# Channel attention and two MLPs: layer by layer, with seven block products for each up product

### What is the reference?

```python
# q, k, v: 6080 x 256 (one batch); w_in 256 x 2048, w_out 2048 x 256 in both layers
qn = q / (np.linalg.norm(q, axis=1, keepdims=True) + 1e-06)    # over the tokens
kn = k / (np.linalg.norm(k, axis=1, keepdims=True) + 1e-06)
s = kn.transpose(0, 2, 1) @ qn / tau                           # 256 x 256
s = s - s.max(-1, keepdims=True)
a = np.exp(s)
a /= a.sum(-1, keepdims=True) + 1e-09
x = v @ a
# layer 1
h = x @ w_in1
g = np.maximum(h, 0.0) ** 2
x = g @ w_out1
# layer 2
h = x @ w_in2
g = h * np.clip(h + 3.0, 0.0, 6.0) / 6.0
out = g @ w_out2
```

### What was edited?

Layer 1 now runs over all tokens and writes its result to a tensor yT in HBM; layer 2 then reads it back. The tokens go in six pairs of tiles (512 + 512, the last 480 + 480) for each layer, and the hidden columns in eight steps of 256, so there are 96 steps. In a step the up product is a product of 2 x 2 blocks, done as seven block products (Strassen's method in Winograd's form): sums and differences of the weight blocks (seven forms, once for each layer, on VectorE) and of the token blocks (seven forms for each pair, on VectorE) are split into hi and lo, and every block product is three matmuls. Two partial sums stay in banks that go on accumulating, so ScalarE copies them out in between (snap1, snap5, snap2), and VectorE adds the copies (add11, add22, add12) before the gates. The down products stay eight for a step. The steps are written out one after another; before, eight pairs of phases were a loop. The product aw is made of plain fp32 matmuls (16 of 512 columns) in place of 48 split ones, into eight banks. The forms of layer 2 replace those of layer 1 in place around the layers' border. GpSimd no longer splits weights.

```diff
+    PAIR = 2 * W
+    PAIRS = -(-TOKENS // PAIR)
+    LAST_HALF = (TOKENS - (PAIRS - 1) * PAIR) // 2
+    STEPS = F // (2 * P)
+    SPANS = 2 * PAIRS
+    N = SPANS * STEPS
...
+    A11, A12, S4, A22, S1, S2, S3, A21 = range(8)
+    B11, B21, T1, T2, T3, B22, T4 = range(7)
+    FORMS = 7
+
+    K11, K22, K12, K21 = range(4)
+    TILE_F = (0, 1, 0, 1)
+    TILE_T = (0, 1, 1, 0)
...
+    WPREP_AT = {42: 0, 43: 1, 45: 2, 47: 3, 48: 4, 50: 5, 51: 6, 53: 7}
...
+        aw_ps = [[bank_x[0], bank_x[1]], [bank_y, bank_z], [sums[0][0], sums[1][0]], [sums[0][1], sums[1][1]]]
...
+            def snap1(n, w):
+                act.wait_ge(u_done[1], n + 1)
+                wait(act, h_ready[K12], n)
+                nc.scalar.activation(snap[:, 0, 0:w], bank_x[n % 2][:, 0:w], ACT.Copy).then_inc(s1_ready, 1)
+
+            def snap5(n, w):
+                act.wait_ge(u_done[3], n + 1)
+                wait(act, h_ready[K22], n)
+                nc.scalar.activation(snap[:, 1, 0:w], bank_y[:, 0:w], ACT.Copy).then_inc(s5_ready, 1)
...
+            def snap2(n, w):
+                act.wait_ge(u_done[4], n + 1)
+                act.wait_ge(h_ready[K11], n + 1)
+                nc.scalar.activation(snap[:, 0, 0:w], bank_x[n % 2][:, 0:w], ACT.Copy).then_inc(s2_ready, 1)
...
+                snap1(n, w)
+                if n > 0:
+                    if n - 1 < HALF_N:
+                        square21(n - 1, w_prev)
+                    round_g(n - 1, K21, w_prev)
+                if second:
+                    relu(n, K11, w)
+                snap5(n, w)
+                round_g(n, K11, w)
+                snap2(n, w)
...
+                if n in WPREP_AT:
+                    round_forms(STEPS + WPREP_AT[n])
+                    round_wo(STEPS + WPREP_AT[n])
+                if g == 0 and s > 0:
+                    take_sums(s - 1, 0)
+                if second:
+                    relu(n, K22, w)
+                    if g == 0 and s > 0:
+                        take_sums(s - 1, 1)
+                    relu(n, K12, w)
+                    if g == 0 and s > 0:
+                        take_sums(s - 1, 2)
+                    relu(n, K21, w)
+                    round_g(n, K22, w)
+                    if g == 0 and s > 0:
+                        take_sums(s - 1, 3)
+                    round_g(n, K12, w)
...
+                nc.vector.tensor_tensor(src[:, S1, :], src[:, A21, :], src[:, A22, :], ALU.add).then_inc(s_ready, 1)
...
+                nc.vector.tensor_tensor(src[:, S3, :], src[:, A11, :], src[:, A21, :], ALU.subtract).then_inc(s_ready, 1)
...
+                nc.vector.tensor_tensor(src[:, S2, :], src[:, S1, :], src[:, A11, :], ALU.subtract).then_inc(s_ready, 1)
...
+                nc.vector.tensor_tensor(src[:, S4, :], src[:, A12, :], src[:, S2, :], ALU.subtract).then_inc(s_ready, 1)
...
+            def add11(n, w):
+                wait(dve, g_ready[K11], n)
+                dve.wait_ge(u_done[2], n + 1)
+                dve.wait_ge(s1_ready, n + 1)
+                nc.vector.tensor_tensor(gate_t[:, K11, 0:w], bank_z[:, 0:w], snap[:, 0, 0:w], ALU.add).then_inc(h_ready[K11], 1)
...
+            X_AT = {0: ((add_x, T1), (add_x, T3)), 1: ((add_x, T2), (rest_x, B11)), 2: ((rest_x, B21), (rest_x, T1)),
+                    3: ((add_x, T4), (rest_x, T2)), 4: ((rest_x, T3), (rest_x, B22)), 5: ((rest_x, T4),)}
...
+                add11(n, w)
+                if n > HALF_N:
+                    rest_g(n - 1, K12, w_prev)
+                gate(n, K11, w)
+                if n > 0:
+                    rest_g(n - 1, K21, w_prev)
...
+                if n in WPREP_AT:
+                    sum_forms(STEPS + WPREP_AT[n])
+                    rest_forms(STEPS + WPREP_AT[n])
+                    rest_wo(STEPS + WPREP_AT[n])
+                add22(n, w)
+                if second:
+                    add12(n, w)
+                    gate(n, K22, w)
+                    gate(n, K12, w)
+                    gate(n, K21, w)
+                    rest_g(n, K22, w)
...
+                    gate(n, K22, w)
+                    add12(n, w)
+                    gate(n, K12, w)
+                    rest_g(n, K22, w)
+                    rest_g(n, K12, w)
...
-                last = None
-                for i, (w_hi, w_lo, a_hi, a_lo, first, final) in enumerate(parts):
-                    if block_wait is not None:
-                        block_wait(i)
-                    nc.tensor.matmul(out, w_hi, a_hi, start=first, stop=False)
-                    nc.tensor.matmul(out, w_hi, a_lo, start=False, stop=False)
-                    last = nc.tensor.matmul(out, w_lo, a_hi, start=False, stop=final)
-                return last
...
+            for b in range(STEPS // 2):
...
+                    for i in range(CB):
+                        last = nc.tensor.matmul(aw_ps[b][m][:, :], eT[:, i, m * P:(m + 1) * P],
+                                                wi1_raw[:, i, b * W:(b + 1) * W], start=(i == 0), stop=(i == CB - 1))
...
+                nc.tensor.matmul(out, a_hi, b_hi, start=first, stop=False, skip_group_check=True)
+                nc.tensor.matmul(out, a_hi, b_lo, start=False, stop=False, skip_group_check=True)
+                return nc.tensor.matmul(out, a_lo, b_hi, start=False, stop=last, skip_group_check=True)
...
+                nc.tensor.matmul(out, w_hi, a_hi, start=first, stop=False)
+                nc.tensor.matmul(out, w_hi, a_lo, start=False, stop=False)
+                ins = nc.tensor.matmul(out, w_lo, a_hi, start=False, stop=final)
+                ins.then_inc(g_used[kk], 1)
...
+            for n in range(N):
+                x = bank_x[n % 2]
+                if n == 0:
+                    pe.wait_ge(aw_staged, 3)
+                wait(pe, gate_ready[K21], n - 1)
+                up(n, x, A11, B11, True, False).then_inc(u_done[1], 1)
+                if n == 0:
+                    pe.wait_ge(aw_staged, 8)
+                wait(pe, h_ready[K11], n)
+                up(n, bank_z, A12, B21, True, True).then_inc(u_done[2], 1)
+                down(n - 1, K11, 0)
+                wait(pe, h_ready[K12], n)
+                up(n, bank_y, S1, T1, True, False).then_inc(u_done[3], 1)
+                down(n - 1, K11, 1)
+                pe.wait_ge(s1_ready, n + 1)
+                up(n, x, S2, T2, False, False).then_inc(u_done[4], 1)
+                down(n - 1, K22, 0)
+                down(n - 1, K22, 1)
+                down(n - 1, K12, 0)
+                pe.wait_ge(s2_ready, n + 1)
+                up(n, x, S3, T3, False, False).then_inc(u_done[5], 1)
+                down(n - 1, K12, 1)
+                pe.wait_ge(s5_ready, n + 1)
+                up(n, bank_y, S4, B22, False, True).then_inc(u_done[6], 1)
+                down(n - 1, K21, 0)
+                pe.wait_ge(h_ready[K22], n + 1)
+                up(n, x, A22, T4, False, True).then_inc(u_done[7], 1)
+                down(n - 1, K21, 1)
+            for kk in (K11, K22, K12, K21):
+                for m in range(CB):
+                    down(N - 1, kk, m)
```

More of the change, by code:

```diff
@@ L38, in channel_attention_mlps, with half, base, transfers @@
     NORM_ROW = 2
[L39 to L54, removed]
-            return 0
[L56 to L88, removed]
+    PAIR = 2 * W
[4 more added lines that the diff above has]
+    N = SPANS * STEPS
+    HALF_N = N // 2
+    A11, A12, S4, A22, S1, S2, S3, A21 = range(8)
[4 more added lines that the diff above has]
+    TILE_T = (0, 1, 1, 0)
+    OUT_ORDER = ((0, 1), (1, 1), (0, 0), (1, 0))
+    STAGES = 3
+    PRE_FORMS = 4
+    WPREP_AT = {42: 0, 43: 1, 45: 2, 47: 3, 48: 4, 50: 5, 51: 6, 53: 7}
+    def half(s):
+        return W if s % PAIRS < PAIRS - 1 else LAST_HALF
+    def base(s):
+        return (s % PAIRS) * PAIR
+    def transfers(c):
+        if c == 0:
+            return 0
+        return 4 if c == KQ_LOADS - 1 else 2
+    def kq_count(c):
+        return 16 * sum(transfers(j) for j in range(c % SLOTS, c + 1, SLOTS))
     ctx = ExitStack()
@@ L129, in channel_attention_mlps @@
+        qinv = work[:, 14 * W + C:15 * W]
+        ssum = work[:, 16 * W:20 * W].rearrange("p (s r c) -> p s r c", s=2, r=GROUP)
+        sum_t = work[:, 16 * W:18 * W].rearrange("p (k n) -> p k n", k=2)
+        wo_raw = work[:, 20 * W:21 * W].rearrange("p (f n) -> p f n", f=2)
+        stage = [work[:, a * W:(a + 2) * W].rearrange("p (j n) -> p j n", j=8) for a in (18, 12, 14)]
+        eT = sb("eT", [P, CB, C])
         ident = sb("ident", [P, P])
@@ L237, in load @@
                 for side, src, whole in ((0, k_rows, k), (1, q_rows, q)):
-                    sp.dma_start(kq[:, side, 0:rows, :], src[:, c * GROUP:c * GROUP + rows, :]).then_inc(done, 16)
+                    sp.dma_start(kq[:, side, 0:rows, :], src[:, c * GROUP:c * GROUP + rows, :]).then_inc(slot_loaded[s], 16)
                     if rows < GROUP:
[L240 to L244, removed]
@@ L271, in _ @@
-            sp.wait_ge(x_ready, CB)
-            load_v(1, W)
```

(223 more changed lines are left out.)

593 lines of the change are left out of this document (255 added, 338 removed).

### Where does the old version spend its time?

One profiled execution on the slowest core, in us unless ns is written; L12 is line 12 of the kernel. 1 busy time (PEld: TensorE's weight loads), 2 busy tenths in 40 slices (PEclk: granted clock), 3 DMA queues, 4 the chain that ended last, 5 costly groups with the idle time before them and its releaser, 6 DMA issues.

```text
span 1127.8 us, 14157 instructions
## 1 busy us (share of the span) xinstructions
PE 1106.0 (98%) x4888; PEld 920.0 (82%) x4888; DVE 587.7 (52%) x886; ACT 498.3 (44%) x882; POOL 57.4 (5%) x56
## 2 busy tenths in 40 slices
PE   7978999999999999999999999999999999999998
PEld 6856888888888888888888888888888888889887
DVE  3676555555555555555555455455455455454454
ACT  4543444444444444444444444444344344344443
POOL 0079300000000000000000000000000000000000
PEclk9978999999999999999999999999999999999999
DMA  7833000000000000000000000000000000000000
GB/s 262 273 115 129 19 1 19 1 19 19 0 19 19 0 19 19 0 19 19 0 19 19 0 19 19 0 19 19 0 19 16 0 19 0 1 18 2 1 19 17
DMA packets 15912, 33.61 MB, mean 30 GB/s; under 512 B 1168, under 2 KB 6928, under 8 KB 15376
## 3 DMA queue, kind: packets, MB, share of 16 engines
q1 hardware_dynamic: 15888, 33.30, 8.9%
HBM read 27.07 MB, written 6.23 MB: 30 GB/s over the span
## 4 chain that ended last, share of the span: by engine, by line
PE 94%; DMA 2%; DVE 2%; SPq 1%; ACT 0%; issue 0%; DVEq 0%; ACTq 0%
PE hid L658 15%; PE hid L660 15%; PE hid L659 15%; PE sumB L658 8%; PE sumB L659 8%; PE sumB L660 8%; PE sumA L658 8%; PE sumA L660 8%; PE sumA L659 8%; DMA slots<-q 2%; PE sumB L634 2%; DVE wo_lo L469 1%; PE sumA L616 0%; DVE work L553 0%; DVE g_lo L561 0%
## 5 line engine op out<-in xcount | busy, mean ns | idle before, releaser
L400 ACT ACTIVATE work<-hid 128x512 f32<-128x512 f32 (+1 forms) x384 | 227.8, 593 | 558.6 <-PE hid L660 558.4
L561 DVE SCALAR_TENSOR_TENSOR g_lo<-work,g_hi 128x512 fp32r<-128x512 f32 (+1 forms) x384 | 266.5, 694 | 3.0 <-ACT g_hi L406 0.6
L555 DVE SCALAR_TENSOR_TENSOR work<-work,hid 128x512 f32<-128x512 f32 (+1 forms) x192 | 130.9, 682 | 248.6 <-ACT work L400 248.6
L553 DVE TENSOR_TENSOR work<-work 128x512 f32<-128x512 f32 (+1 forms) x192 | 136.0, 709 | 234.5 <-ACT work L400 234.5
L406 ACT ACTIVATE g_hi<-work 128x512 fp32r<-128x512 f32 (+1 forms) x384 | 238.2, 620 | 9.9 <-DVE work L553 6.4
L658 PE MATMUL hid<-x_hi,aw_hi 128*128 128x512 f32 (+1 forms) x384 | 149.2, 389 | 0.2 <-DVE x_lo L457 0.2
L660 PE MATMUL hid<-x_hi,aw_lo 128*128 128x512 f32 (+1 forms) x384 | 149.2, 389 | 0.0
L659 PE MATMUL hid<-x_lo,aw_hi 128*128 128x512 f32 (+1 forms) x384 | 149.1, 388 | 0.0
L658 PE MATMUL hid<-y_hi,wi_hi 128*128 128x512 f32 (+1 forms) x384 | 148.8, 387 | 0.1
L660 PE MATMUL hid<-y_hi,wi_lo 128*128 128x512 f32 (+1 forms) x384 | 148.8, 387 | 0.0
L659 PE MATMUL hid<-y_lo,wi_hi 128*128 128x512 f32 (+1 forms) x384 | 148.6, 387 | 0.0
(11 more groups left out here) (91 smaller groups left out, 930.4 us busy)
## 6 DMA issues: line engine op xcount, KB each, us to landing
v_raw<-vT SPq DMA_DIRECT2D x11, 512.0 KB, 3.7
outT<-work SPq DMA_DIRECT2D x11, 512.0 KB, 2.8
slots<-k SPq DMA_DIRECT2D x10, 512.0 KB, 4.3
slots<-q SPq DMA_DIRECT2D x10, 512.0 KB, 6.7
slots<-w_in SPq DMA_DIRECT2D x4, 1024.0 KB, 7.1
slots<-w_out SPq DMA_DIRECT2D x4, 1024.0 KB, 5.7
slots<-k SPq DMA_DIRECT2D x4, 128.0 KB, 2.4
slots<-q SPq DMA_DIRECT2D x4, 128.0 KB, 2.7
```

What stands on the lines that cost most here:

```text
L400: nc.scalar.activation(relu_t[:, f % 2, 0:width], hid[f % HBANKS][:, 0:width], ACT.Relu, bias=(0.0 if layer == 1 else 3.0)).then_inc(relu_ ...
L553: ins = nc.vector.tensor_tensor(dst, r, r, ALU.mult)
L555: ins = nc.vector.scalar_tensor_tensor(out=dst, in0=r, scalar=6.0, in1=hid[f % HBANKS][:, 0:width], op0=ALU.min, op1=ALU.mult)
L561: nc.vector.scalar_tensor_tensor(out=g_lo[:, f % GSLOTS, 0:width], in0=gate_t[:, f % GSLOTS, 0:width], scalar=(1.0 if layer == 1 else 1.0 ...
```

### How fast was the old version?

| | before |
|---|---|
| time, median of 3 runs (lowest to highest) | 1127.97 us (1127.12 to 1130.07) |
| span of the profiled execution | 1127.8 us |
| TensorE (PE) busy | 1106.0 us, 98% |
| VectorE (DVE) busy | 587.7 us, 52% |
| ScalarE (ACT) busy | 498.3 us, 44% |
| GpSimd (POOL) busy | 57.4 us, 5% |
| DMA read from and written to HBM | 27.07 MB and 6.23 MB |
| chain that ended last: PE, DMA, DVE | 94%, 2%, 2% |

### What was predicted before the run?

The prediction took TensorE to bound the kernel and summed 80 us for the start, 965 us for the layers' matmuls and 40 us of returning idle time (11 + 8 + 13 + 8) to 1085 us, with a range of 1066 to 1118 us.

### What happened to the run time?

| | before | after |
|---|---|---|
| time, median | 1127.55 us | 1097.51 us |
| lowest to highest | 1125.27 to 1130.07 us | 1094.43 to 1099.62 us |
| span of the profiled execution | 1127.8 us | 1097.8 us |
| PE busy | 1106.0 us | 1056.4 us |
| DVE busy | 587.7 us | 807.7 us |

The account below looks back on a forecast made before the run.

Parts of the forecast that it names:

- TensorE bounds, and the matmuls removed are worth 64 us: In the layers: TensorE sets the pace; 45 matmuls a step in place of 48 take 965 us, not 1029, saving 64 us.
- The start of the layers at 80 us: Before the layers: aw begins at 65 us, its 16 plain fp32 matmuls take 14 us, so layer 1 could begin at 80 us.
- The 11 us lost in the first two steps: Start of layer 1: TensorE idle time of 11 us in two steps where VectorE also prepares weight forms.
- 8 us at the layers' border: Between the layers: 8 us of TensorE idle time, as a set of forms adds 3 us to each of eight steps.
- 13 us at pair starts and in layer 2: At pair starts and in layer 2: 13 us of TensorE idle time, because the copies come late.
- The end: At the kernel's end: 8 us lost.
- The other side, a chain that doesn't fit in layer 2: Layer 2: copies, adds and gates don't fit under the matmuls; 48 steps of 11.3 us or more, about 1140 us; slower, chance 0.10.

### Why was the prediction right on the whole, and where it was wrong?

The balance of the traces. The matmuls are counted from one start to the next: 0.2267 us for 512 columns (442 in 100.19 us of the kernel after), 0.2167 us for 480 (278 in 60.24 us near its end) and 0.203 us for 448 (18 in 3.65 us near the end of the kernel before). In the third column no weights are prepared inside the steps.

| us | before | after | weights in the steps left out |
|---|---|---|---|
| span | 1127.8 | 1097.8 | 1066.9 |
| first up product begins | 78.0 | 80.8 | 81.1 |
| matmuls of the layers | 1035.5 | 972.1 | 972.1 |
| what is left: idle time, low clock, the end | 14.3 | 44.9 | 13.7 |

**The main cause.** The kernel is 30 us faster because TensorE, which sets the pace, has 45 matmuls where it had 48 (-63.4 us by the table). It is not 60 us faster because the weights are now prepared inside the steps, where VectorE and ScalarE have to do it ahead of a sum that TensorE waits for (+30.6 us), and the layers begin 2.8 us later. Both halves were tested. The test kernels were timed beside the kernel before, which took 1129.8 and 1130.1 us there, so differences are taken from the ratios to it and not from the times alone. With the three matmuls of every step put back, in the new order of the work, the kernel took 1158.1 us, 59 us more. With no weights prepared inside the steps it took 1068.4 us, 31 us less, and what its trace leaves over (13.7 us) is that of the kernel before (14.3 us).

**How the sum missed by 12 us.** The forecast of 1085 us was 80 us for the start, 965 us for the matmuls and 40 us of losses. The trace has 80.8, 972.1 and 44.9 us, together 1097.8 us, the span of the profiled execution.

**TensorE bounds, and the matmuls removed are worth 64 us: right.** The count gives 63 us. The matmuls that stay take 7 us more than forecast. The prediction said that 443 begin in 100 us, but that number counts those at both edges of the window too; 441 begin, which is 4 us over the layers. It also scaled the narrow matmuls by their columns, and they cost 3 us more (below).

**The start of the layers at 80 us: right in this trace, and partly luck.** The product of attention and w_in1 begins at 65.2 us in both kernels. In plain fp32 a matmul of 512 columns took 0.86 us at a granted clock of 1.00 (1.72 us for four records, of which a matmul has two), against an estimate of 0.9 us; only the first four were slower, 5.9 us in all. The first up product began at 80.8 us, 2.8 us later than before. The test kernels have the same start, and there it began between 75.6 and 81.1 us, so a single trace fixes this term no better than to some 5 us. In the traces of all the kernels with this start the product itself took 14.4 to 15.8 us, against 12.8 us before. The trace roughly bears out a rule of the Trainium skill, "FP8 and Floating Point Precision", section "TensorE Precision Notes", by which true fp32 takes four passes through the array: 0.86 us is 3.8 times the 0.2267 us of one split matmul.

**The 11 us lost in the first two steps: the step of the prediction that was most off.** It was 24 us. TensorE waited twice for the sum add22, 11.6 us in all. Ahead of add22 stand two sets of weight forms and two blocks of w_out in each of these steps. The forecast counted operations of VectorE, but not the waits between the two engines and not the loads: all blocks of w_out pass through one buffer, so the second of each step can be asked for only when the first is converted, and it landed 2.6 us later. With the blocks moved to one in each step the kernel took 1090.7 us, 8 us less; with the conversions in place and the loads left out 1095.6 us, some 4 us less, a difference at the edge of what can be measured. With the forms spread too it took 1090.2 us, no better by the times; by the traces the start then lost 2 us less. 8 us of the 24 are lost with no weights in the steps as well. In these TensorE waits 3.4 us for the copy snap1, because ScalarE first has to finish the weights that are prepared ahead of the first step. The kernel before lost 9.7 us in the first 200 matmuls of its layers.

**8 us at the layers' border: it was twice that.** Layer 2's weights cost 16 us by the traces and 17 by the times. Without them the kernel took 1082.5 us, and TensorE had 898 matmuls between 500 and 700 us in place of 828. A set held add22 for 3.65 us where 3 us were assumed, 1.0 us of it VectorE idle between its sums and the rounding on ScalarE. TensorE waited for add22 in all eight steps that prepare a set, up to 2.0 us, for 11.5 us in total.

**13 us at pair starts and in layer 2: didn't happen.** From 200 to 500 us and from 700 to 1000 us TensorE was busy for all of the 600 us, pair starts included. VectorE was busy for 74% and 78% of those stretches, so about 7.5 and 8.0 us of a step of 10.2 us; that the chain fits there was right, and the copies come in time as well. This miss partly cancels the two above: 40 us of losses were forecast and 45 us are left over in the trace. That the sum of the losses came so near is luck; 13 us of it stood for something that didn't happen.

**The end: half of the 8 us forecast.** From 1000 to 1093.2 us TensorE was busy for 93.15 us, so it doesn't wait for the last gates. After the last matmul 4 us pass with the copies and the stores.

**The other side, a chain that doesn't fit in layer 2: out.** It would have hidden extra matmuls, and there it hid none: the window from 700 to 1000 us holds 1325 matmuls with seven products and with eight. Of the 65 us that the 288 extra matmuls are worth, 5 hide by the traces: 1.7 at the start and 2.9 at the border, where TensorE waits anyway.

What stays open: how the 24 us of the start split between loads, conversions and forms, since times and traces give the loads a different share. A start with all the weights prepared before the first step wasn't tried; the 3.4 us wait for snap1 says that what stands there delays the first step too.

### What carries over to other kernels?

When matmuls set the pace, a method that saves an eighth of a product's matmuls is worth what they cost, as long as its copies and sums fit under the rest; here they did with a fifth of VectorE to spare. Check the places where one-time work shares the engines' order with that chain: the few steps that also prepared weights, 12 of 96, gave back half of the gain. Place one-time work so that one step has no more of it than its slack, spread its uses so that its load can be asked for earlier (a second buffer might do the same; it wasn't tried), and don't let two engines hand it to and fro just ahead of something that the bounding engine waits for. When two traces are compared, line them up at the same piece of work: here the layers began up to 5 us apart, and a window at fixed times would have counted that as gain.

### What did the runs show of the hardware that was not expected?

- In the first steps, waits of TensorE cost more than their length. After the wait of 3.5 us that ended at 86.92 us matmuls of 512 columns began 0.43 us apart instead of 0.23, the granted clock was 0.50 from 90 to 100 us (1.2 GHz in place of 2.4), and the pace was 0.23 us again only at 103.7 us, after another wait of 7.15 us had come in between. In the first 45 us of the layers the matmuls were 7.8 us slower in this way and at the restarts, beside 16.1 us of idle time. The half-clock step agrees with the Trainium skill, "TensorE: Matmul & The Clock Gate", section "Wait — 56ns, not 53.3ns?", which has 426.7 ns for 512 columns at 1.2 GHz. By the same section it would be 215.7 ns at 2.4 GHz; the traces have 226.7 ns, each matmul here with new weights, and the measurement decides.
- Narrower matmuls save less than their columns: 480 columns took 0.2167 us where 15/16 of 0.2267 is 0.2125, and 448 columns 0.203 us where 7/8 is 0.1984. For the 720 narrow matmuls of the kernel after that is 3 us.
- ScalarE and VectorE kept their times with 35% and 37% more work on them: over the whole execution, rounding a gate took 620 ns before and 625 after, and its rest 694 and 682 ns.
